# Windowed attention, soft mixture of experts and SoLU layer on one core: round 0 as straight TensorE code, weight pieces redistributed, V of round 15 and part of the turning of c moved, fewer repeated products

## What was changed

Round 0's scores stand before the TensorE loop, which has eight passes instead of nine. The 24 pieces of w1 are spread otherwise over the rounds. The load of V of round 15 stands before the wait for all scores. Of the six groups of c, four are turned before the second expert product, one behind it and one behind the product that turns its sum; all the repeated products (`turning`) inside and behind the second expert product are gone, but for the last two before the tiles. Counts that several semaphores were given ahead are gone or smaller.

```diff
-        PIECES_IN = (2, 2, 2, 2, 1, 1, 2, 1, 1, 2, 1, 1, 2, 1, 1, 2)
+        PIECES_IN = (1, 2, 2, 2, 1, 1, 1, 1, 1, 1, 1, 1, 1, 2, 3, 3)
+        CT_BANK = (2, 3, 2, 3, 7, 3)
...
+            load_v(G - 1)
             sp.wait_ge(scored, G)
             load_weight(sp, RS)
-            load_v(G - 1)
...
-            pool.wait_ge(ct_out, NG)
+            pool.wait_ge(ct_out, NG - 2)
...
-            with pe.Fori(0, 9) as k:
-
-                m = (k * 15 + 7) // 16
-                done = (k * 3) // 8
-                with pe.If(k >= 1):
-                    pe.wait_ge(fixed_in, 16)
-                    pe.wait_ge(kw_set, 4)
-                    pe.wait_ge(shifted, 1)
-                    scores(1)
...
+            pe.wait_ge(kw_set, 2)
+            scores(0)
+            pe.wait_ge(fixed_in, 16)
+            pe.wait_ge(kw_set, 4)
+            pe.wait_ge(shifted, 1)
+            with pe.Fori(0, 8) as k:
+
+                q = (k * 15) // 8
+                m = (k * 15 + 6) // 16
+                scores(1)
...
+            def turn_c(g):
+
                 wait(pe, ct_out, g - 1)
                 for n in range(4):
-                    last = pe.transpose(psum[:, 2 + g % 2, n * P:(n + 1) * P],
+                    last = pe.transpose(psum[:, CT_BANK[g], n * P:(n + 1) * P],
                                         c4[:, 4 * g + n].rearrange("t a s -> t (a s)"), ident)
                 last.then_inc(ct_turned, 1)
 
-            pe.wait_ge(h1_picked, 4)
+            pe.wait_ge(c4_ready, 1)
+            for g in range(NG - 2):
+                turn_c(g)
+
             for e in range(E):
                 n = E + e
-                if n == 2 * E - 2:
-                    turning(7, 3)
+                if e % 2 == 0:
+                    pe.wait_ge(h1_picked, e // 2 + 1)
                 if n < 2 * E - 1:
                     wait_weight(pe, n)
                 w = weight(n)
                 for c in range(FC1):
                     if n == 2 * E - 1 and c % (FC1 // 2) == 0:
-                        turning(7, 1 + 2 * (c // (FC1 // 2)))
                         pe.wait_ge(w_last[c // (FC1 // 2)], 16)
...
-            turning(7, 2)
+            turn_c(NG - 2)
             pe.wait_ge(y2_out, 1)
-            pe.wait_ge(ct_out, NG)
...
             last.then_inc(so_mm, 1)
-            turning(7, 1)
+            turn_c(NG - 1)
             pe.wait_ge(so_out, 1)
...
+            pe.wait_ge(ct_out, NG)
             turning(7, 2)
```

More of the change, by code:

```diff
@@ L210, in wait_weight @@
                 pe.wait_ge(w_loaded[n], 16)
-        XT_AHEAD, X_AHEAD, P_AHEAD, E_AHEAD, V_AHEAD = 4, 3, 2, 1, 16
         PIECES = RS * DC
-        PIECES_IN = (2, 2, 2, 2, 1, 1, 2, 1, 1, 2, 1, 1, 2, 1, 1, 2)
+        PIECES_IN = (1, 2, 2, 2, 1, 1, 1, 1, 1, 1, 1, 1, 1, 2, 3, 3)
+        CT_BANK = (2, 3, 2, 3, 7, 3)
         ITER = G + 5
@@ L305, in _ @@
         def _(pool):
[L307 to L311, removed]
+            pool.memset(ones[:], 1.0).then_inc(consts_set, 1)
+            pool.memset(cst[:, 0:1], 1e-9).then_inc(xT_out, 1)
             pool.memset(cst[:, 1:2], 1e-6).then_inc(slot_out, 1)
@@ L317, in keep @@
             def keep(g):
-                pool.wait_ge(x_done, g + 1 + X_AHEAD)
+                pool.wait_ge(x_done, g + 1)
                 if g % HP == 0:
@@ L350, in tile @@
                 if h and not (isinstance(i, int) and i < 3):
+                    if isinstance(i, int) and i == 3:
+                        pool.wait_ge(ct_out, NG)
                     pool.wait_ge(h_ready, i - 1)
@@ L428, in _ @@
                 act.wait_ge(ct_turned, g + 1)
-                act.activation(cT[:, g * 4 * P:(g + 1) * 4 * P], psum[:, 2 + g % 2, :], ACT.Copy)\
+                act.activation(cT[:, g * 4 * P:(g + 1) * 4 * P], psum[:, CT_BANK[g], :], ACT.Copy)\
                     .then_inc(ct_out, 1)
@@ L686, in logits @@
             def logits(done, p_left):
-                pe.wait_ge(xT_out, done * HP + XT_AHEAD)
+                pe.wait_ge(xT_out, done * HP + 1)
                 pe.wait_ge(p_out, p_left)
@@ L703, in wait_pv @@
             def wait_pv(g, p, loads):
-                pe.wait_ge(p_out, g + 1 + P_AHEAD)
-                pe.wait_ge(v_in[p], loads + V_AHEAD * p)
-                pe.wait_ge(x_done, g + X_AHEAD)
+                pe.wait_ge(p_out, g + 1)
+                pe.wait_ge(v_in[p], loads)
+                wait(pe, x_done, g)
             def pv(p):
@@ L722, in turn_logits @@
                 pe.wait_ge(d_exp, done)
-                pe.wait_ge(xT_out, x_left)
+                pe.wait_ge(xT_out, x_left + 1)
                 for i in range(TQ):
@@ L753, in slots_of, with turn_p @@
                 last.then_inc(slot_mm, 1)
-            def turn_p(expected, p, kw_next, shifted_next):
-                pe.wait_ge(exped, expected)
+            def turn_p(g, p, kw_next, shifted_next):
+                pe.wait_ge(exped, g + 1)
                 for t in range(T):
@@ new lines, in _ @@
+            scores(0)
[6 more added lines that the diff above has]
+                scores(1)
+                with pe.If(k >= 1):
+                    with pe.If((k % 2) * 8 + k >= 11):
+                        logits(k // 2, k * 2)
+                    pe.wait_ge(slot_out, k // 4 + (k * 11) // 64 + 1)
+                    pe.wait_ge(xT_out, q)
+                    pe.wait_ge(x_done, q)
+                    turn_x(0, q + 1, k * 16)
+                    pv(1)
+                    with pe.If((k % 2) * 8 + k >= 11):
+                        turn_logits(k // 2, q)
+                turn_p(k * 2, 0, m * 4 + 6, m * 2 + 2)
+                with pe.If(k < 7):
@@ L789, in _ @@
                     scores(0)
                 with pe.If(k >= 1):
[L791 to L804, removed]
+                    pe.wait_ge(xT_out, k * 2)
@@ new lines, in _ @@
+                    pe.wait_ge(x_done, k * 2)
+                    pe.wait_ge(l_out, (k + 1) // 2)
+                    turn_x(1, k * 2 + 1, k * 16 + 16)
+                with pe.If(k < 1):
+                    wait_pv(0, 0, 16)
+                pv(0)
+                turn_p(k * 2 + 1, 1, m * 4 + 8, m * 2 + 3)
+                with pe.If((k % 2) * 8 + k >= 11):
+                    with pe.If(k == 5):
+                        slots_of(1, k * 2, (k // 2) * 4)
+                    with pe.If(k % 4 == 3):
+                        slots_of(0, k * 2, (k // 2) * 4)
@@ L808, in _ @@
             pe.wait_ge(slot_out, B - 1 + 1)
-            pe.wait_ge(xT_out, 14 + XT_AHEAD)
+            pe.wait_ge(xT_out, 14 + 1)
             turn_x(0)
@@ L812, in _ @@
                 logits_part(lt_bank(B - 1), c)
-            pe.wait_ge(x_done, G + X_AHEAD)
-            pe.wait_ge(xT_out, 15 + XT_AHEAD)
+            pe.wait_ge(x_done, G)
+            pe.wait_ge(xT_out, 15 + 1)
             turn_x(1)
@@ L817, in _ @@
                 if c == DC - 1:
-                    pe.wait_ge(xT_out, G + XT_AHEAD)
+                    pe.wait_ge(xT_out, G + 1)
                 last = logits_part(lt_bank(B - 1), c)
@@ L821, in _ @@
             turning(0, 2)
-            turn_logits(B, G + XT_AHEAD)
+            turn_logits(B, G)
             pe.wait_ge(x_kept, G)
@@ L836, in _ @@
             last.then_inc(slot_mm, 1)
-            pe.wait_ge(p_out, G + P_AHEAD)
+            pe.wait_ge(p_out, G)
             pe.wait_ge(tot_folded, 1)
@@ L873, in _ @@
                     last.then_inc(h1_turned, 1)
-            pe.wait_ge(c4_ready, 1)
-            for g in range(NG):
+            def turn_c(g):
                 wait(pe, ct_out, g - 1)
                 for n in range(4):
-                    last = pe.transpose(psum[:, 2 + g % 2, n * P:(n + 1) * P],
+                    last = pe.transpose(psum[:, CT_BANK[g], n * P:(n + 1) * P],
                                         c4[:, 4 * g + n].rearrange("t a s -> t (a s)"), ident)
                 last.then_inc(ct_turned, 1)
-            pe.wait_ge(h1_picked, 4)
+            pe.wait_ge(c4_ready, 1)
+            for g in range(NG - 2):
+                turn_c(g)
             for e in range(E):
                 n = E + e
-                if n == 2 * E - 2:
-                    turning(7, 3)
+                if e % 2 == 0:
+                    pe.wait_ge(h1_picked, e // 2 + 1)
                 if n < 2 * E - 1:
```

## What the kernel has to compute

```python
# q, k, v: (4, 8, 768, 64); mem_k, mem_v: (4, 8, 8, 64)
for c in range(24):                                  # chunks of 32 queries
    k_full = concat(mem_k, k[max(0, 32*c - 16) : min(768, 32*c + 40)])   # the same for v
    out[chunk c] = softmax(q_c @ k_full.T / 8) @ v_full
x = out.transpose(0, 2, 1, 3).reshape(3072, 512)

logits = x @ phi                                     # phi: (512, 32)
slot_input = softmax(logits, axis=0).T @ x           # (32, 512), 4 slots for each of 8 experts
slot_out[e] = relu(slot_input[e] @ w1[e]) @ w2[e]    # w1: (8, 512, 1024), w2: (8, 1024, 512)
x = softmax(logits, axis=1) @ slot_out               # c @ slot_out

h = x @ w_in                                         # (512, 1024)
solu = h * softmax(h)
out = layer_norm(solu) * g_ln @ w_out                # (1024, 512)
```

## The kernel as it stood

| | before |
|---|---|
| median of three runs | 346.68 us |
| the profiled execution's own time | 347.12 us |
| its span in the trace | 345.1 us |
| TensorE busy | 304.4 us (88%) |
| VectorE / ScalarE / GpSimd busy | 183.0 / 156.2 / 91.6 us |
| read from HBM / written | 63.58 / 6.29 MB |

### Its profile

The page is one execution under the profiler, slowest core; times in us unless marked ns, Lnnn a source line. Parts: engine busy times, 40 slices in busy tenths (PEclk is TensorE's granted clock), DMA queues, the critical chain, the costliest instruction groups (busy, mean ns, idle before and its releaser), DMA issues.

```text
span 345.1 us, 11307 instructions
## 1 busy us (share of the span) xinstructions
PE 304.4 (88%) x4642; PEld 224.9 (65%) x4642; DVE 183.0 (53%) x296; ACT 156.2 (45%) x264; POOL 91.6 (27%) x229
## 2 busy tenths in 40 slices
PE   0477679888876999999977999999999999999996
PEld 0365567565754543534556888888888888888884
DVE  0357366465651376000597667656756765666540
ACT  1034235445543411400574575565566556655641
POOL 2322444334311000000031324223422332243230
PEclk9999899999999999999999999999999999999999
DMA  7899999999999999999200100100010011001001
GB/s 302 310 311 374 418 390 402 356 391 400 413 362 428 395 365 397 435 416 423 103 0 2 62 30 30 61 30 30 30 61 30 30 46 45 30 30 61 30 32 61
DMA packets 14703, 70.08 MB, mean 203 GB/s; under 512 B 1632, under 2 KB 1760, under 8 KB 13024
## 3 DMA queue, kind: packets, MB, share of 16 engines
q1 hardware_dynamic: 14688, 69.87, 51.6%
HBM read 63.58 MB, written 6.29 MB: 202 GB/s over the span
## 4 chain that ended last, share of the span: by engine, by line
PE 69%; DMA 10%; issue 6%; DVE 6%; ACT 4%; POOL 3%; POOLq 0%; ACTq 0%; DVEq 0%
PE psum L945 37%; DMA qk<-in_qk_dram 10%; PE psum L961 6%; PE psum L896 4%; PE psum L859 4%; PE psum L673 4%; PE psum L926 3%; POOL kW L330 2%; PE psum L762 2%; PE psum L681 2%; PE psum L737 2%; PE psum L715 2%; DVE Wl L607 1%; PE psum L700 1%; ACT e_sb L450 1%
## 5 line engine op out<-in xcount | busy, mean ns | idle before, releaser
L945 PE MATMUL psum<-Wh,utH 128*128 128x512 f32 x192 | 77.0, 401 | 2.7 <-DVE utL L599 2.7
L945 PE MATMUL psum<-Wl,utH 128*128 128x512 f32 x192 | 75.0, 391 | 0.0
L945 PE MATMUL psum<-Wh,utL 128*128 128x512 f32 x192 | 74.8, 389 | 0.0
L599 DVE TENSOR_TENSOR utL<-psum,utH 128x512 fp32r<-128x512 f32 x48 | 33.1, 691 | 52.5 <-ACT utH L466 52.5
L450 ACT ACTIVATE e_sb<-psum,negmax 128x1024 f32<-128x1024 f32 x24 | 26.8, 1116 | 39.1 <-DVE negmax L619 39.1
L945 PEld LDWEIGHTS psum<-Wh,utH 128*128 128x128 f32 x192 | 36.1, 188 | 10.1 <-DVE utL L599 3.5
L945 PEld LDWEIGHTS psum<-Wl,utH 128*128 128x128 f32 x192 | 36.0, 188 | 7.7
L945 PEld LDWEIGHTS psum<-Wh,utL 128*128 128x128 f32 x192 | 36.2, 188 | 6.7
L488 DVE TENSOR_REDUCE nmax<-psum 128x12 f32<-128x768 f32 x16 | 15.3, 958 | 40.2 <-PE psum L673 40.2
L673 PE MATMUL psum<-kW,qk 64*32 64x64 f32 x1536 | 20.3, 244 | 15.1 <-POOL kW L331 8.6
L364 POOL TENSOR_TENSOR st<-ssq,cst 128x1 f32<-128x1 f32 x24 | 4.8, 202 | 103.5 <-ACT junk L470 103.5
(11 more groups left out here) (124 smaller groups left out, 424.9 us busy)
## 6 DMA issues: line engine op xcount, KB each, us to landing
ring<-in_w_dram SPq DMA_DIRECT2D x32, 512.0 KB, 7.4
qk<-in_qk_dram SPq DMA_DIRECT2D x16, 784.0 KB, 6.9
slot<-in_w_dram SPq DMA_DIRECT2D x6, 2048.0 KB, 11.5
v_even<-in_v_dram SPq DMA_DIRECT2D x8, 780.0 KB, 6.6
v_odd<-in_v_dram SPq DMA_DIRECT2D x8, 780.0 KB, 5.9
out_dram<-o_sb SPq DMA_DIRECT2D x24, 256.0 KB, 2.0
w_in<-in_w_in_dram SPq DMA_DIRECT2D x2, 1024.0 KB, 11.0
ring<-in_w_dram SPq DMA_DIRECT2D x1, 2048.0 KB, 14.3
```

Of the source, the lines that this page charges most:

```text
L599: dve.tensor_tensor(utL[:, pp, cs, :].rearrange("p c t -> p (c t)"), psum[:, 4 + half, :], utH[:, pp, cs, :].bitcast(F32).rearrange("p c t ...
L945: last = pe.matmul(psum[:, 6 + p, :], a[:, p, c, :], w[:, c, :], start=(c == 0 and a is utH and w is Wh), stop=(c == FC2 - 1 and w is Wl))
```

## Measured

The kernel became slower by 0.7%: 349.88 us (median of 20 runs, 346.29 to 353.15) where the kernel before took 346.92 us (20 runs).

What follows compares the result with a forecast made beforehand. Bound by the DMA engines up to about 164 us, behind that by TensorE. Gains of 2.0, 1.0 and 0.6 us made 3.6, less 1.5 for the clock: 2.1 us net, so 344.6 us, range 341.3 to 348.0.

Steps and rivals of the forecast that it cites:

- Straight code: Round 0 outside the loop: most of TensorE's 4.65 us idle before the second scores falls to the softmax's own chain.
- The DMA engines were to gain 2.0 us: Closed transfer gaps: 1.4 us in the window from 8.6 us and at most 0.6 us in that from 122 us.
- some 7 us earlier: TensorE's arrival at the expert products after the attention, an estimate; it counts only as far as transfers close their gaps.
- Fewer early pieces: Early attention rounds: q and k come sooner, removing waits such as 2.69 us for kW, with no byte taken away.
- 1.56 us of fillers: Repeated products before the last half of the last product go; 1.0 us taken as more than the wait they cover.
- The lighter chain behind: Behind the last product, turning c stands in place of fillers: 0.6 us gained.
- The slow clock: TensorE, without fillers, waits for the last matrices; one slow stretch in the last products and behind them costs 1.5 us.
- The strongest way to the other side: Slow clock from the last two matrices through w_in, 4 us and more; early DMA idle 1.5 us; time about 348.6 us.

## Review

### Why the prediction was wrong

The forecast was 344.6 us, 0.6% faster, with a range up to 348.0; the kernel took 349.88 us, 0.7% slower.

**The main cause.** The last half of the last expert matrix landed at 163.4 us instead of 161.0, and everything behind waits for it: the DMA engines had carried less by then, 58.67 MB by 156 us instead of 59.54, where the forecast had them gain. The change took load from them at two places. First, with round 0's scores in front of the loop, TensorE ran into a first pass whose instructions were not yet on the engine. It stood for them about 2.0, 1.98 and 1.03 us, the third scores ended at 23.00 us instead of 21.48, the load that waits for them was issued 9.0 us behind the loads before it instead of 3.4 us, and from 17.2 to 26 us the DMA engines were busy 47% of the time instead of 94%. By 34 us 1.53 MB were missing. With this part alone the kernel took 349.54 us, ratio 1.0096 (1.0043 to 1.0149). Second, of the 24 pieces of 512 KB of w1 that fill the load queue in the attention, fewer were issued early: 18 by 94 us, where the kernel before had issued 21, and three pieces are 1.57 MB. With the new pieces and the earlier V of round 15 alone the kernel took 348.60 us, ratio 1.0044 (1.0021 to 1.0066), and moved 23.8 MB from 34 to 98 us instead of 25.1.

In the changed kernel, and in the one with the pieces and V alone, the loss comes from the late landing of the last matrices: TensorE began the expert products only 0.4 us later than before in the one, 1.2 us earlier in the other, and then waited for the transfers (1.40 and 3.08 us in the changed kernel, 1.57 and 1.50 us in the other, where the kernel before has no such wait). With round 0 alone in straight code TensorE was itself 3.3 us late there, and whether its delay or the bytes set the time is open. From the windows of the traces, MB moved (length times GB/s, added up):

| kernel | by 34 us | by 98 us | by 156 us | short of before at 156 us, at 0.42 MB per us | longer span |
|---|---|---|---|---|---|
| before | 10.98 | 36.06 | 59.54 | | |
| changed | 9.45 | 34.24 | 58.67 | 2.1 us | 2.1 us |
| only round 0 straight | 9.48 | 34.44 | 58.32 | 2.9 us | 3.4 us |
| only pieces and V | 10.27 | 34.08 | 58.59 | 2.3 us | 2.1 us |
| changed, loop of nine passes back | 10.51 | 34.30 | 58.63 | 2.2 us | 4.3 us |
| changed, repeated products back | 9.61 | 33.70 | 57.84 | 4.0 us | 3.3 us |
| changed, four pieces moved forward | 10.69 | 33.52 | 57.83 | 4.1 us | 4.9 us |
| only the tail | 11.03 | 36.18 | 59.25 | 0.7 us | 0.6 us |

These are one trace each, and the spans of single runs differ by some us. But the missing bytes, over the rate of the full queue, give the longer span within 0.8 us in all rows but one, that with the loop of nine passes back. There the clock was 0.62 from 164 to 172 us, and the profiled execution was the slowest of ten, 2.3 us above their median.

The two losses do not add, and neither is needed for the other: the changed kernel with the old loop put back took 348.86 us, ratio 1.0066 (1.0034 to 1.0099), and with the loop as changed its ratio was 1.0070. The attention's lighter rounds catch up TensorE's time after the gap (the sixteenth scores end at 96.76 us; with the straight code and the old pieces they end at 101.79 us), but not the bytes. By 98 us every kernel with either part or both is 1.6 to 2.5 MB short. That the shortfall is set by what the load queue has been allowed to issue by then fits these rows and the count of pieces, but no run tested it by itself.

**Point by point.**

- Straight code was to take most of the 4.65 us before the second scores down: right for that wait (2.33 us are left, behind the softmax). The step that failed is taking this wait as the only one of its kind. With the loop's empty first pass three instruction transfers came at 4.2, 9.85 and 10.75 us, and part of the 4.65 us is their price: the second scores started 2.65 us after the softmax step that they follow in the changed kernel within 0.35 us. In the straight code they came at 15, 19, 22 and 26 us, where the next scores, and behind them the next loads, waited for them.
- The DMA engines were to gain 2.0 us from closed gaps at 8.6 and 122 us. This is the term that turned the sum: both windows rose to a share of 0.98, but the windows from 17.2 to 34 us lost 0.47 x 8.8 and 0.16 x 8.0 us, 5.4 us, and at 156 us the engines were 0.87 MB or 2.1 us behind instead of 2.0 us ahead. The sum counted only gaps that could close and put new ones at nothing.
- TensorE was to reach the expert products some 7 us earlier: it started them at 124.37 us, 0.4 us later than before. The sixteenth scores ended 1.3 us earlier (96.76 instead of 98.06 us), and the wait for V of round 15 (2.50 us instead of 1.99) and products at a granted clock of 0.87 from 112 to 122 us (1.00 before) took that back.
- Fewer early pieces were to bring q and k sooner, while no byte was taken away: q and k did come sooner (GpSimd's wait for them from 34 to 100 us fell from 25.0 to 17.4 us, with the pieces and V alone to 22.5 us), and the wait of 2.69 us for the key windows fell to 1.70. But the gaps were priced by the DMA share alone, while at shares of 1.00 and 1.01 the rate in the kernel before was 382 GB/s in one window and 428 in another; what was moved from 34 to 98 us fell by 1.3 MB when the pieces came later.
- Of the 1.56 us of fillers (repeated products) before the last half, 1.0 us was taken as more than the wait that they cover: wrong. In the kernel before, the last half landed at 161.0 us (issued at 148.4, 12.6 us to landing) and its product started at 161.19: at most 0.2 us was to be had.
- The lighter chain behind was to give 0.6 us: from the last half's start to the SoLU loop's first product it was 7.92 us before and 7.87 us after, so 0.05 us. With the tail alone changed (c turned later, repeated products gone) the ratio was 0.9978 (0.9949 to 1.0006).
- The slow clock was charged with 1.5 us: the granted clock did fall, to a mean of 0.79 of 2.4 GHz from 156 to 164 us, and the seventh matrix with the first half of the eighth took 4.48 us. But the last half had not landed, and its product ran at full speed; with the fillers back the clock was 1.00 and the kernel took 350.32 us, no less. The mechanism was there, and its price nearly nothing here.
- The strongest way to the other side (348.6 us) named idle DMA engines in the early rounds, at 1.5 us, and put 4 us on the clock. It came near the measured time, but by luck: the order was the other way round.

The Trainium skill, page "Runtime: NRT & Kernel Launch", section "Instruction fetch mechanics", says that an engine fetches its instructions over a DMA queue of its own in blocks of 16 KiB, and that crossing a block is mostly hidden. The traces agree on the blocks (ten transfers of together 0.16 MB on the instruction queue) and not on the hiding: 1.98 us at one such place with a DMA share of 14.5% from 19 to 22 us, and 4.47 us at the same place with the queues full. The same section says that branches to code that is not loaded cause such stalls and that kernels prefer unrolled code. The second scores agree with it (4.65 us idle behind the pass that only jumps, 2.33 us in straight code); the rounds behind them do not, for there it was the straight code that stood.

What stays open: how much of the second loss is the pieces' and how much V's, which no run separates, and whether V of round 15 first is worth anything by itself. Its product still waited 1.73 us with the pieces and V alone, 1.99 us in the kernel before and 2.50 us in the changed one. In the first and the last of these six pieces are issued just in front of it, instead of three.

### What to carry to other kernels

In a stretch bound by DMA, do the sum in bytes moved by a given moment, and count for each moved transfer what the queue holds at its old place as well as at its new one. A busy share near 1.00 does not say that nothing more would fit (here it went with 382 and with 428 GB/s): look at GB/s. A pass in which an engine only jumps over its code can be worth more than it costs, as it was in the kernel before (taken out alone, ratio 1.0096); before taking it out, find the instruction transfers in the trace and ask what hangs on the engine when they come. When a part taken out of a changed kernel wins nothing back, as the straight code did here, look for a second loss that the first one hid. Fillers in front of a wait for a transfer can be priced only from the landing time of that transfer.

### What the runs showed of the hardware

- Instruction transfers share the DMA engines with data. In three kernels nine of them lie 2.3 to 2.5 us before the end of a stand of TensorE, with the engines empty or full; the same stand of TensorE took 1.98 us with the engines 14.5% busy around it and 4.47 us with them 97.1% busy. In the second case the transfer came 2.2 us later.
- The place of such a stand can be inside a group of equal matmuls, behind 13 of 96, with no semaphore near it.
- Without fillers, TensorE's waits of 2.4 to 3.1 us for a matrix were followed by a granted clock of 0.79 over 8 us, and with the old loop put back by 0.62 from 164 to 172 us, where it did cost time: four transposes of c took 1.12 us there instead of 0.66. These are means over a window between the levels of 1.2 and 2.4 GHz.
